# Late and raw weights loaded by SyncE, the second perceptron of TensorE written out without a loop, VectorE's sums of x moved between the two low parts

## The edit

Three parts. First, SyncE issues the late slices (`load_late_in`, `load_late_out`) and the raw pieces (`load_raw_w`); they count on semaphores of their own, and GpSimd keeps only arithmetic and the stores of the sums. In SyncE's list the load of x for tile 9 stands behind those of round 2, the store of tile 8 behind the raw unit 9, and the load of x for tile 10 behind the last raw unit, 15. Second, TensorE's loop over tiles 11 to 16 is written out. Third, in the tiles of pairs, quarters are split one step earlier (steps 2 to 4, were 3 to 5), and `quarter_in_lo` and `sum_x` stand before VectorE's second low part of the step, were behind it.

```diff
-QUARTER_STEPS = {3: 0, 4: 1, 5: 2}
+QUARTER_STEPS = {2: 0, 3: 1, 4: 2}
+SUM_STEPS = {5: 0, 6: 1}
...
@@ sync
+            def load_late_in(f):
+                slot = f % 2
+                if f >= 2:
+                    sp.wait_ge(w_in_lo, FT + f - 1)
+                sp.dma_start(late_w[:, 2 * slot, :].rearrange("p (kt n) -> p kt n", kt=KT),
+                             w_in_dram[1][f]).then_inc(late_w_in_loaded[slot], DMA)
+            def load_late_out(f):
+                slot = f % 2
+                if f >= 2:
+                    sp.wait_ge(w_out_lo, FT + f - 1)
+                sp.dma_start(late_w[:, 2 * slot + 1, :], w_out_dram[1][f]).then_inc(late_w_out_loaded[slot], DMA)
+            def load_raw_w(u):
+                i, j = u // 2, u % 2
+                if u >= 2:
+                    sp.wait_ge(w_summed, 4 * (u - 1))
+                for m in range(2):
+                    sp.dma_start(w_raw[:, u % 2, m, :, :],
+                                   w_in_dram[1][i + m * SLICE_PAIRS][:, j::2, :]).then_inc(w_raw_loaded[u % 2], DMA)
...
+            sp.wait_ge(qk_turned, NG - EARLY)
+            for f in range(2):
+                load_late_in(f)
+            for f in range(2):
+                load_late_out(f)
             store(LAST_A, mid[LAST_A - 1])
             sp.wait_ge(headed, NG)
-            sp.wait_ge(stored, DMA * LAST_A)
-            load_x(TILES)
-            store(TILES, mid[TILES - 1])
+            load_raw_w(0)
+            load_raw_w(1)
+            for f in range(FT + 2):
+                if f + 2 < FT:
+                    load_late_in(f + 2)
+                if 2 <= f < FT:
+                    load_late_out(f)
+                if f % 2 == 0 and f >= 2:
+                    load_raw_w(f // 2 + 1)
+                if f == 2:
+                    sp.wait_ge(stored, DMA * LAST_A)
+                    load_x(TILES)
+                if f == FT:
+                    store(TILES, mid[TILES - 1])
+            for u in range(FT // 2 + 2, UNITS):
+                load_raw_w(u)
             sp.wait_ge(stored, DMA * TILES)
             sp.wait_ge(x_lo, GROUPS * (TILES + 1))
             load_x(TILES + 1)
...
@@ gpsimd
             for f in range(FT + 2):
                 if f < FT:
                     weights_in(f, 1, late_w)
-                    if f + 2 < FT:
-                        load_in(f + 2, 1, late_w)
                 if f >= 2:
                     weights_out(f - 2, 1, late_w)
-                    if f < FT:
-                        load_out(f, 1, late_w)
                 if f % 2 == 0 and f >= 2:
                     sum_w(f // 2 - 1)
-                    load_raw_w(f // 2 + 1)
             for u in range(FT // 2, UNITS):
                 sum_w(u)
-                if u + 2 < UNITS:
-                    load_raw_w(u + 2)
...
@@ tensor
-            tile_of_pairs(TILES + 1, 0)
-            with pe.Fori(TILES + 2, END - 1, 2) as t:
-                tile_of_pairs(t, 1)
-                tile_of_pairs(t + 1, 0)
-            tile_of_pairs(END - 1, 1)
+            for t in range(TILES + 1, END):
+                tile_of_pairs(t, t % 2)
...
@@ vector, tile_of_pairs
                     for half in range(2):
+                        if goes_on and half == 1 and i in QUARTER_STEPS:
+                            quarter_in_lo(t, par, QUARTER_STEPS[i])
+                        if goes_on and half == 1 and i in SUM_STEPS:
+                            sum_x(t, SUM_STEPS[i])
                         dve.wait_ge(hid_hi, s + half + 1)
                         nc.vector.tensor_tensor(hid[:, half, LO, :], h_sums[:, half, :], ...
...
-                    if goes_on and i in QUARTER_STEPS:
-                        quarter_in_lo(t, par, QUARTER_STEPS[i])
-                    if goes_on and i in (5, 6):
-                        sum_x(t, i - 5)
```

More of the change, by code:

```diff
@@ L171, in build_program @@
         w_out_loaded = [sem(f"w_out_loaded{i}") for i in range(2)]
+        late_w_in_loaded = [sem(f"late_w_in_loaded{i}") for i in range(2)]
+        late_w_out_loaded = [sem(f"late_w_out_loaded{i}") for i in range(2)]
         w_in_hi, w_in_lo, w_out_hi, w_out_lo = map(sem, ("w_in_hi", "w_in_lo", "w_out_hi", "w_out_lo"))
@@ L424, in _, with load_in, load_out @@
         def _(pool):
[L425 to L437, removed]
+            def load_in(f):
+                slot = f % 2
+                if f >= 2:
+                    pool.wait_ge(w_in_lo, f - 1)
+                pool.dma_start(stage[:, 2 * slot, :].rearrange("p (kt n) -> p kt n", kt=KT),
+                               w_in_dram[0][f]).then_inc(w_in_loaded[slot], DMA)
+            def load_out(f):
+                slot = f % 2
+                if f >= 2:
+                    pool.wait_ge(w_out_lo, f - 1)
+                pool.dma_start(stage[:, 2 * slot + 1, :], w_out_dram[0][f]).then_inc(w_out_loaded[slot], DMA)
             def weights_in(f, phase, place):
@@ L455, in normalise @@
                                         ALU.mult).then_inc(normed, 1)
[L457 to L464, removed]
             def sum_w(u):
@@ L504, in _ @@
             pool.wait_ge(k_turned, 3)
-            load_in(0, 0, stage)
+            load_in(0)
             normalise(0, 0)
@@ L508, in _ @@
             normalise(1, 1)
-            load_in(1, 0, stage)
+            load_in(1)
             normalise(2, 0)
-            load_out(0, 0, stage)
+            load_out(0)
             pool.wait_ge(normed, 4)
             weights_in(0, 0, stage)
-            load_in(2, 0, stage)
+            load_in(2)
             weights_in(1, 0, stage)
             pool.wait_ge(p_turned, 4)
-            load_out(1, 0, stage)
-            load_in(3, 0, stage)
+            load_out(1)
+            load_in(3)
             weights_out(0, 0, stage)
-            load_out(2, 0, stage)
+            load_out(2)
             for f in range(2, FT + 1):
@@ L524, in _ @@
                 if f + 2 < FT:
-                    load_in(f + 2, 0, stage)
+                    load_in(f + 2)
                 weights_out(f - 1, 0, stage)
                 if f + 1 < FT:
[L528 to L536, removed]
+                    load_out(f + 1)
             for f in range(FT + 2):
@@ L864, in weights_in @@
             def weights_in(f, phase, place):
-                n = FT * phase + f
-                act.wait_ge(w_in_loaded[f % 2], DMA * (n // 2 + 1))
+                act.wait_ge((w_in_loaded, late_w_in_loaded)[phase][f % 2], DMA * (f // 2 + 1))
                 nc.scalar.copy(w_in[:, :, HI, f * P:(f + 1) * P],
@@ L870, in weights_out @@
             def weights_out(f, phase, place):
-                n = FT * phase + f
-                act.wait_ge(w_out_loaded[f % 2], DMA * (n // 2 + 1))
+                act.wait_ge((w_out_loaded, late_w_out_loaded)[phase][f % 2], DMA * (f // 2 + 1))
                 nc.scalar.copy(w_out[:, f, HI, :], place[:, 2 * (f % 2) + 1, :]).then_inc(w_out_hi, 1)
```

## The program it belongs to

```python
# q, k, v: (8, 8, 576, 64); attention inside chunks of 64 tokens, one softmax per chunk and head
attn = softmax(q_c @ k_c.T / sqrt(64));  x = attn @ v_c          # x: 4608 tokens x 512
h = x @ moe_w_in;  x = relu(h) ** 2 @ moe_w_out                  # 512 -> 2048 -> 512
h = x @ moe2_w_in                                                # 512 -> 2048
g = where(h >= 1, h, where(h <= -1, 0, (h + 1) ** 2 / 4))
out = g @ moe2_w_out                                             # 2048 -> 512
```

## Where the time went without the edit

| | |
|---|---|
| median of 3 runs | 1647.74 us |
| profiled execution | 1648.7 us, its span 1646.5 us |
| TensorE busy | 1612.4 us, 98% of the span |
| weight loads of TensorE | 1382.5 us, 84% |
| VectorE busy | 1073.4 us, 65% |
| ScalarE busy | 629.0 us, 38% |
| GpSimd busy | 276.8 us, 17% |
| mean granted clock of TensorE | 0.993 |

### Its profile

One profiled execution on the slowest core, in us unless ns is written; L12 is line 12 of the kernel. 1 busy time (PEld: TensorE's weight loads), 2 busy tenths in 40 slices (PEclk: granted clock), 3 DMA queues, 4 the chain that ended last, 5 costly groups with the idle time before them and its releaser, 6 DMA issues.

```text
span 1646.5 us, 28290 instructions
## 1 busy us (share of the span) xinstructions
PE 1612.4 (98%) x10446; PEld 1382.5 (84%) x10446; DVE 1073.4 (65%) x2125; ACT 629.0 (38%) x1495; POOL 276.8 (17%) x346
## 2 busy tenths in 40 slices
PE   8999999999999999999988999999999999999999
PEld 6888888888888888888767888999989898989898
DVE  5788677766667677741114567777766767686765
ACT  5554444444443444444442233323233333232322
POOL 5640000000000000003889800000000000000000
PEclk9999999999999999999999999999999999999999
DMA  9532111212121111112334263434343433434341
GB/s 199 129 92 67 29 53 39 65 34 58 39 65 39 36 50 32 52 39 90 123 121 151 94 190 103 155 97 148 91 153 103 153 102 100 135 104 153 103 123 57
DMA packets 164154, 154.98 MB, mean 94 GB/s; under 512 B 117152, under 2 KB 117152, under 8 KB 161712
## 3 DMA queue, kind: packets, MB, share of 16 engines
q0 software_dynamic: 42784, 96.55, 19.6%
q1 hardware_dynamic: 118576, 55.92, 12.6%
q10 hardware_dynamic: 2656, 0.66, 0.2%
HBM read 125.83 MB, written 27.26 MB: 93 GB/s over the span
## 4 chain that ended last, share of the span: by engine, by line
PE 89%; POOL 5%; issue 2%; DVE 2%; DMA 1%; ACT 1%; ACTq 0%; DVEq 0%; POOLq 0%
PE banks L660 24%; PE banks L584 24%; PE banks L656 21%; PE banks L629 18%; POOL w_in_split L443 1%; PE banks L711 1%; PE banks L723 1%; POOL w_out_split L448 1%; POOL shared L430 1%; POOL shared L463 1%; POOL shared L484 0%; POOL shared L437 0%; DMA shared<-in_k_dram 0%; DMA stage<-in_moe_w_out_dram 0%; DVE v_and_probs_t L1317 0%
## 5 line engine op out<-in xcount | busy, mean ns | idle before, releaser
L584 PE MATMUL banks<-x_t_split,w_in_split 128*128 128x512 f32 x1908 | 455.9, 389 | 0.0
L656 PE MATMUL banks<-hidden_split,w_out_split 128*128 128x512 f32 x1728 | 422.5, 394 | 10.3 <-DVE hidden_split L1254 10.3
L584 PEld LDWEIGHTS banks<-x_t_split,w_in_split 128*128 128x128 f32 x1908 | 358.6, 188 | 74.7
L660 PE MATMUL banks<-w_out_split,hidden_split 128*128 128x512 f32 x1728 | 408.8, 392 | 5.6 <-ACT stage L929 5.6
L656 PEld LDWEIGHTS banks<-hidden_split,w_out_split 128*128 128x128 f32 x1728 | 325.3, 189 | 80.7 <-issue 12.2
L660 PEld LDWEIGHTS banks<-w_out_split,hidden_split 128*128 128x128 f32 x1728 | 321.9, 189 | 70.3 <-issue 5.9
L1254 DVE TENSOR_TENSOR hidden_split<-banks,hidden_split 128x512 fp32r<-128x512 f32 x144 | 99.6, 692 | 220.9 <-ACT banks L956 219.8
L1328 DVE TENSOR_TENSOR hidden_raw<-banks,hidden_raw 128x256 f32<-128x256 f32 x448 | 176.7, 421 | 82.1 <-PE banks L629 77.7
L951 ACT ACTIVATE banks<-banks 128x512 f32<-128x512 f32 x144 | 84.6, 587 | 352.5 <-PE banks L584 351.9
L1035 ACT ACTIVATE hidden_relu<-hidden_raw 128x512 f32<-128x512 f32 x128 | 80.9, 632 | 330.6 <-DVE hidden_raw L1328 233.2
L629 PE MATMUL banks<-x_sums_split,w_in_split 128*128 128x256 f32 x1536 | 197.2, 284 | 2.4 <-ACT hidden_raw L1027 1.2
(11 more groups left out here) (102 smaller groups left out, 1111.8 us busy)
## 6 DMA issues: line engine op xcount, KB each, us to landing
w_in_split<-w_in_sums_split POOLq DMA_DIRECT2D x64, 1024.0 KB, 5.5
mlp_out_t<-stage SPq DMA_DIRECT2D x9, 1024.0 KB, 3.9
v_and_probs_t<-mlp_out_t SPq DMA_DIRECT2D x9, 1024.0 KB, 6.8
shared<-in_q_dram SPq DMA_DIRECT2D x68, 128.0 KB, 3.0
shared<-in_k_dram SPq DMA_DIRECT2D x68, 128.0 KB, 3.2
v_and_probs_t<-in_v_dram SPq DMA_DIRECT2D x66, 128.0 KB, 3.1
w_in_sums_split<-shared POOLq DMA_DIRECT2D x16, 512.0 KB, 3.0
out_dram<-stage SPq DMA_DIRECT2D x8, 1024.0 KB, 5.1
```

Of the source, the lines that this page charges most:

```text
L584: last = nc.tensor.matmul(h_ps[:, bank, :], w_in[:, kt, w, cols], x_t[:, par, x, kt, :], start=(kt == 0 and w == HI and x == HI), stop=(kt ...
L656: last = nc.tensor.matmul(acc[:, j, :], w_out[:, of_w, w, cols], hid[:, half, x, :], start=first, stop=end)
L660: last = nc.tensor.matmul(acc[:, j, :], hid[:, half, w, cols], w_out[:, of_w, x, :], start=first, stop=end)
```

## A guess before measuring

The prediction took GpSimd's late rounds in the change of weights as the main bound, plus TensorE's loop gaps and VectorE's order; 15.7 + 8.4 + 2.9 = 27.0 us gained gave 1620.7 us, range 1611 to 1632.

## Timing with the edit

New time over old: 0.9842, so faster.

The changed kernel takes 1622.31 us, the median of four runs (1620.91 to 1623.18), against 1647.74 for the kernel before in the same comparison (four runs, 1647.69 to 1649.88). The ratio is 0.9842, 95% interval 0.9825 to 0.9859. The forecast was 1620.7, its range 1611 to 1632. The profiled execution took 1620.9 us, its span 1619.0, against 1648.7 and 1646.5.

The account below looks back on a forecast made before the run.

Parts of the forecast that it names:

- Part one, the bound: Change of weights, tile 8: without load issues GpSimd's round falls from 15.46 to 10.2 us, below TensorE's 10.88; 24.2 us regained.
- Part one, x for tile 10: Tile 9, slice 9: x issued at 895.0 lands late, ScalarE waits 9.4 us, TensorE 5.5; 8.0 us given back.
- Part one, VectorE against GpSimd: Tile 9: denser GpSimd work delays VectorE's operations; some 1.9 us of delay are hidden, 0.5 us taken as loss.
- Rival two: Tile 9: VectorE and GpSimd hold each other up, 10 to 15 us go, 1631 to 1636 us; chance 0.15.
- Part two: TensorE's loop, tiles 11 to 16: two branch gaps worth 8.9 us go, VectorE's loop costs 0.5 back; 8.4 us gained.
- Part three: Tiles of pairs: VectorE's new order shortens one step from 10.92 to 10.50 us in 7 tiles; 2.9 us gained.
- The sum: Whole kernel: 15.7 + 8.4 + 2.9 = 27.0 us gained, span 1619.5, execution 1621.7, median 1620.7 us.
- rival one: Tile 9: x for tile 10 lands in time, saving 8.0 us, 1612.7 us; chance 0.2.
- One sign: Tiles of pairs: no "issue" wait at TensorE's loop, and TensorE's tiles 84.0 us apart.

Follow-up runs that it names:

- The padded kernel: Changed kernel with GpSimd doing each low part of the late w_in slices twice and every second one of w_out, loads still on SyncE: 1640.56 us, ratio 0.9954.
- the two kernels in which x is in time: Changed kernel with the load of x for tile 10 moved from behind raw unit 15 to behind unit 10 (1615.31 us) or unit 13 (1614.72 us).

## Looking back

### Why the prediction was right, step by step

- **Part one, the bound.** GpSimd's round was forecast at 10.2 us of work under a pace of 10.88, and the trace has 10.88 with 0.95 us of waiting in the round, 9.9 of work. All 24.2 us of the earlier trace rows went. The padded kernel shows the cause.
- **Part one, x for tile 10.** Issue forecast at 895.0, measured 894.68; ScalarE's need forecast at 892.4, measured 893.2; TensorE's `down` of slice 9 forecast as one late block, and it was that one. The issue came out so near by luck in part: `sum_w(8)` began 1.2 us later than forecast, at 863.26, and the units took 5.6 us each and not 5.9. ScalarE's wait was 7.18 us and not 9.4, TensorE's 3.7 and not 5.5, the loss 5.6 and not 8.0. The term that was mis-sized most is the landing, 5.7 us after the issue by the chain where the median of 6.8 was taken; the slow matmuls after the wait cost 1.7 and not 2.5. But this is one execution, and perhaps a mild one: with VectorE unrolled x took longer and 7.2 us were lost, and the medians of the two kernels in which x is in time lie 7.0 and 7.6 us below the changed one.
- **Part one, VectorE against GpSimd.** 0.5 us were set aside; no wait of TensorE shows it. VectorE's low parts beside GpSimd took up to 0.98 us in place of 0.69, never 3.45 as in the earlier trace rows, and the 1.9 us in hand covered them; that the margin is what did it is argued, not tried. Rival two did not happen.
- **Part two.** The branch gaps went, 9.0 us. What comes next was named rightly, VectorE's own loop, but priced at 0.25 us each; it is 1.19 and 1.43. The failed number is the 1.13 us of the earlier trace rows, taken from a place where VectorE turned back in the first perceptron; in the tiles of pairs it stood 1.73 and 1.98 us by "issue". TensorE was idle 0.98 and 1.22 us. The other 0.2 us of each step are no slow matmuls: the twelve after the wait end in 1.66 us, the twelve before it in 1.60, and undisturbed they give way to the next after 1.44. Net 6.4 us by the trace, forecast 8.4; the run with VectorE written out gave the difference back. The larger figure could not be read in the trace before: there VectorE's gap lies inside a wait of 3.69 us for TensorE, whose own loop turned back at the same place.
- **Part three.** Forecast 0.42 us in 7 tiles, 2.9 us; in the trace every one is gone, and alone it measured 3.2.
- **The sum.** By the traces 24.2 - 5.6 + 6.4 + 2.9 = 27.9, less 0.6 by which the start of the kernel was later, 27.3 of the 27.5 us of the spans. The forecast had 27.0. Part one was forecast 2.9 us too low (2.4 for x, 0.5 for VectorE), part two 2.0 too high, and the later start of 0.6 was not in it: they nearly cancel, and that the total agrees better than its terms is luck. With x in time the forecast would have been rival one's 1612.7; the kernels with x in time take 1615.3 and 1614.7, and VectorE's loop (2.0) and the later start (0.6) are about that difference.
- One sign failed: the tiles were to be 84.0 us apart, and the two in which VectorE's loop turns back take 85.2 and 85.4.
- The median lies 1.4 us above the profiled run, while for the kernel before it lay 1.0 below, as the forecast assumed. That is why the forecast was 1.6 us low by the median and 0.8 high by the profiled execution. A slower landing of x in the other runs would be enough for it; they have no trace, so it stays open.

### What to carry to other kernels

An engine that does arithmetic in a stage where it sets the pace should not issue the loads of that stage: its issue slots and the waits in front of them were a third of its round. When a load moves into another engine's list, look at what stands behind it there: the load that it pushes back may be wanted at a fixed moment, and asking for that moment in the old trace gave issue and need within 1 us and the wait within 2.2. When one engine's loop is written out, its partners' loops come up next. Their gap can be hidden behind the first one's and then stands in no row of the old trace; a figure from another place can be too small.

### Of the hardware

- The run-to-run spread of about 2 us has, besides the landing of x where it is late, one source that the traces show, in a part that nobody changed: the attention scores of the fifth group near 33 us, where TensorE waits for ScalarE's copy. It is 0.59 us in the kernel before, 1.11 in the changed one and 2.16 in the execution of part three alone, which took 1650.1 us where that kernel's median is 1645.2; there the twelve matmuls behind the wait took 4.52 us and not 3.02. In that execution also one gap of TensorE's loop cost 5.6 us; the others, in three kernels, cost 4.4 to 4.6.

```profile
34.80 0.74 PE L724 MATMUL banks<-shared 64*64 64x64 f32 x32 [2.16 <-ACT shared L907]
35.48 4.52 PE L585 MATMUL banks<-x_t_split,w_in_split 128*128 128x512 f32 x12
```

- Why a turn back costs VectorE 1.7 to 2.0 us in one place and 1.1 in another was not tried.
- A wait of TensorE is followed by slow matmuls in some cases and hardly in others, and its length alone does not decide. In the kernel before, 2.03 us of idle time at 810 stand in front of a block of 4.58 us, and 2.25 us at 856 in front of one of 3.01. What decides is left open.
